# A Strassen scheme for the first channel product of a retention and gated MLP kernel

**Profiler page.** The page is one execution under the profiler, slowest core; times in us unless marked ns, Lnnn a source line. Parts: engine busy times, 40 slices in busy tenths (PEclk is TensorE's granted clock), DMA queues, the critical chain, the costliest instruction groups (busy, mean ns, idle before and its releaser), DMA issues.

```text
span 484.0 us, 7201 instructions
## 1 busy us (share of the span) xinstructions
PE 475.5 (98%) x2744; PEld 405.7 (84%) x2744; DVE 202.4 (42%) x340; ACT 169.6 (35%) x301; POOL 101.9 (21%) x87
## 2 busy tenths in 40 slices
PE   8899989999999999999999999999999999999997
PEld 5688878888888888888888888888888889999997
DVE  4888886322326543222322541222321775521530
ACT  2534465323336424323333422323331652221212
POOL 2544531232222211232222111232222040000000
PEclk9999999999999999999999999999999999999999
DMA  8999952500000000000000005000002000011003
GB/s 283 373 292 322 323 221 98 250 0 0 0 1 1 0 1 0 0 0 0 0 1 2 0 1 216 12 0 0 0 0 88 0 1 1 1 65 66 0 1 130
DMA packets 8150, 33.30 MB, mean 69 GB/s; under 512 B 832, under 2 KB 2496, under 8 KB 5824
## 3 DMA queue, kind: packets, MB, share of 16 engines
q1 hardware_dynamic: 7712, 32.46, 18.2%
q10 hardware_dynamic: 416, 0.53, 0.3%
HBM read 29.84 MB, written 3.15 MB: 68 GB/s over the span
## 4 chain that ended last, share of the span: by engine, by line
PE 92%; DMA 4%; DVE 1%; SPq 1%; issue 0%; ACT 0%; DVEq 0%
PE bank L1042 10%; PE bank L954 9%; PE bank L955 9%; PE bank L956 9%; PE bank L943 9%; PE bank L944 9%; PE bank L945 9%; PE bank L1057 7%; DMA w2raw<-w 3%; PE bank L968 2%; PE bank L973 2%; PE bank L969 2%; PE bank L1000 2%; PE bank L999 2%; PE bank L998 2%; PE bank L826 2%
## 5 line engine op out<-in xcount | busy, mean ns | idle before, releaser
L340 POOL TENSOR_TENSOR w2l<-w2raw,w2h 128x512 fp32r<-128x512 f32 x48 | 63.7, 1327 | 214.7 <-ACT w2h L445 214.7
L682 DVE SCALAR_TENSOR_TENSOR hl<-bank,hh 128x512 fp32r<-128x512 f32 x48 | 33.2, 691 | 168.1 <-ACT hh L451 168.1
L943 PE MATMUL bank<-uth,w1h 128*128 128x512 f32 x192 | 74.9, 390 | 1.3 <-DVE utl L672 1.3
L945 PE MATMUL bank<-uth,w1l 128*128 128x512 f32 x192 | 74.7, 389 | 0.0
L944 PE MATMUL bank<-utl,w1h 128*128 128x512 f32 x192 | 74.7, 389 | 0.0
L954 PE MATMUL bank<-hh,w2h 128*128 128x512 f32 x192 | 74.7, 389 | 0.0
L955 PE MATMUL bank<-hl,w2h 128*128 128x512 f32 x192 | 74.7, 389 | 0.0
L956 PE MATMUL bank<-hh,w2l 128*128 128x512 f32 x192 | 74.7, 389 | 0.0
L451 ACT ACTIVATE hh<-bank 128x512 fp32r<-128x512 f32 x48 | 28.7, 598 | 89.0 <-PE bank L945 89.0
L445 ACT ACTIVATE w2h<-w2raw 128x512 fp32r (+1 forms) x48 | 30.2, 630 | 67.6 <-PE bank L956 66.3
L943 PEld LDWEIGHTS bank<-uth,w1h 128*128 128x128 f32 x192 | 36.0, 188 | 8.9 <-issue 1.5
(11 more groups left out here) (89 smaller groups left out, 679.8 us busy)
## 6 DMA issues: line engine op xcount, KB each, us to landing
att<-attn SPq DMA_DIRECT2D x7, 1152.0 KB, 7.8
w1raw<-w SPq DMA_DIRECT2D x4, 1024.0 KB, 7.8
w2raw<-w SPq DMA_DIRECT2D x4, 1024.0 KB, 9.2
att<-attn SPq DMA_DIRECT2D x10, 384.0 KB, 5.1
out_T<-stage SPq DMA_DIRECT2D x7, 384.0 KB, 2.3
winraw<-w_in SPq DMA_DIRECT2D x1, 2048.0 KB, 11.4
wsp_raw<-w_sp SPq DMA_DIRECT2D x1, 1920.0 KB, 7.4
tab<-decay SPq DMA_DIRECT2D x7, 258.0 KB, 4.1
```

Of the source, the lines that this page charges most:

```text
L340: nc.gpsimd.tensor_tensor(w2l[k][:, :], w2raw[:, f, :], raw(w2h[k])[:, :], ALU.subtract).then_inc(w2_lo, 1)
L682: nc.vector.scalar_tensor_tensor(out=hl[k][:, :], in0=hid_ps[k][:, :], scalar=0.0, in1=raw(hh[k])[:, :], op0=ALU.max, op1=ALU.subtract).th ...
L943: mm(hid_ps[k][:, :], w1h[k][:, s], uth[t % 2][:, c, :], start=(c == 0), stop=False)
L945: m = mm(hid_ps[k][:, :], w1l[k][:, s], uth[t % 2][:, c, :], start=False, stop=(c == CT - 1))
```

**Old kernel.**

| what | value |
|---|---|
| median of 3 runs | 485.77 us |
| the profiled execution, own time | 485.74 us |
| its span in the trace | 484.0 us |
| PE (matmul) busy | 475.5 us, 98% |
| DVE (VectorE) busy | 202.4 us, 42% |
| ACT (ScalarE) busy | 169.6 us, 35% |
| POOL (GpSimd) busy | 101.9 us, 21% |
| share of PE in the chain that ended last | 92% |
| granted TensorE clock | 1.0 |
| read from and written to HBM | 29.84 MB, 3.15 MB |

**Reference program.**

```python
# attention: 2 batches x 8 heads, 768 tokens, head size 64
state = gamma * state + k[t] (outer) v[t];  y[t] = scale * q[t] @ state
# first block: 2 x 768 tokens, d = 512, f = 2048
h = (x.transpose(0, 2, 1) @ U @ V).transpose(0, 2, 1)
u = x + h
x = u + np.maximum(u @ w_ch1, 0.0) @ w_ch2
# second block: d_ff = 1024
h = np.maximum(x @ w_in, 0.0);  u, v = h[..., :512], h[..., 512:]
v_s = w_spatial @ normalise(v) + b_spatial
out = (u * v_s) @ w_out
```

**Change tried.** The two blocks of `f`, the two halves of `d` and the two halves of a token tile (256 tokens each) form a 2 x 2 by 2 x 2 block product, and it is computed with seven products of sums of blocks. A product (`product(n, q)`) is 2 channel blocks x 3 matmuls of 256 columns, so a pair of f blocks takes 42 matmuls of 256 columns where it took 24 of 512. `n` counts pairs of f blocks (8 per tile, 24 in all). The sums of weight blocks (4 per pair, `weight_sums`) are formed on VectorE, the token sums (4 per tile, `token_sum`) on GpSimd; every operand is rounded and its rest taken (`round_w1`, `rest_w1`, `round_b`, `rest_b`). ScalarE copies three of the products out of PSUM (`copy_pr`), VectorE adds them to others (`sum_c`), and one block stays in PSUM. The raw channel weights no longer lie in SBUF: two pieces of 512 KB of each are loaded ahead, for every token tile again. The split tokens `bh`, `bl` exist once. `in_proj` is split into groups placed between products. Attention takes the four items of batch 0 first, then those of batch 1, and the first weight and token sums are made during it. Loops with a counter register are written out. The spatial weights are loaded after the last product, not during the third tile. The diff is cut to its core.

```diff
+        S_OF = {2: 1, 3: 0, 4: 2, 5: 3}
+        T_OF = {2: 1, 3: 0, 4: 2, 6: 3}
+
+        def w_block(k, i, j):
+            return w1raw[k][:, i, 2 * P * j:2 * P * (j + 1)]
+
+        def w_operand(k, q):
+            if q in S_OF:
+                return wsum[:, S_OF[q], :]
+            return {0: w_block(k, 0, 0), 1: w_block(k, 0, 1), 6: w_block(k, 1, 1)}[q]
+
+        def u_block(t, i, j):
+            return u[:, 2 * i:2 * i + 2, t * TW + j * HT:t * TW + (j + 1) * HT]
+
+        def tsum(t):
+            return tsum_late if t else tsum_early
+
+        def b_operand(t, q):
+            if q in T_OF:
+                return tsum(t)[:, T_OF[q], :, :]
+            return {0: u_block(t, 0, 0), 1: u_block(t, 1, 0), 5: u_block(t, 1, 1)}[q]
+
         block = ctx.enter_context(nc.Block())
-
-
-
...
+            for i in range(NI - 2):
+                k = i % 2
+                sp.wait_ge(sc_done, 2 * i + 2)
+                sp.wait_ge(k_decayed, i + 1)
+                sp.wait_ge(q_decayed, i + 1)
+                load_qk(i + 2, k)
+                sp.wait_ge(y_done, 2 * i + 2)
+                load_tab(i + 2, k)
+                load_v(i + 2, k)
+                if i == 0:
+                    load_w1(0)
+                elif i == 3:
+                    load_w1(1)
+                elif i >= 4:
+                    load_w2(i - 4)
             sp.wait_ge(u_done, 2 * NI)
-            for q in range(2, 4):
-                sp.dma_start(w2raw[:, 4 * q:4 * q + 4, :], w2[:, 4 * q:4 * q + 4, :]).then_inc(w2b_loaded, 16)
...
+            for n in range(2, NN):
+                sp.wait_ge(w1_lo, NQ * (n - 1))
+                load_w1(n)
+                sp.wait_ge(w2_lo, 2 * (n - 1))
+                load_w2(n)
+            sp.wait_ge(pr_done, NQ * NN)
...
+            decays(0)
+            for i in range(NI):
+                mask_b(i)
+                if i < NI - 1:
+                    decays(i + 1)
+                if i == 1:
+                    pool.wait_ge(vraw_loaded, 16)
+                    pool.wait_ge(v_hi, 1)
+                    pool.wait_ge(k_decayed, i + 2)
+                    nc.gpsimd.tensor_tensor(vst[R:2 * R, :], vraw[R:2 * R, :], raw(vst)[R:2 * R, :],
+                                            ALU.subtract).then_inc(v_lo, 1)
+                    pool.wait_ge(v_lo, 1)
+                elif i == 2:
+                    first_weight_sums()
+                elif i == 3:
+                    first_weight_rest(range(0, 4))
+                elif i == 4:
+                    first_weight_rest(range(4, NQ))
+                elif i == 5:
+                    token_sum(0, 0)
+                    token_sum(0, 1)
+                elif i == 6:
+                    token_sum(0, 2)
+                    token_sum(0, 3)
+            first_token_rest(range(NQ))
+
+                for j in range(NP):
+                    n = t * NP + j
+                    if n:
+                        rest_w2(n - 1, 1)
+                    if t and j == 1:
+                        rstds(t - 1)
+                    rest_w2(n, 0)
+                    if t < NT - 1 and 3 <= j <= 6:
+                        token_sum(t + 1, j - 3)
+            rest_w2(NN - 1, 1)
...
+            def copy_pr(n, s):
+                dst, q = ((p1, 0), (p16, 2), (p5, 3))[s]
+                act.wait_ge(pr_done, NQ * n + q + 1)
+                if n:
+                    act.wait_ge(c_sum, 3 * n)
+                src = pr_ps[n % 2][:, 0:HT] if s < 2 else pr_ps[1 - n % 2][:, HT:TW]
+                nc.scalar.activation(dst[:, :], src, ACT.Copy).then_inc(pr_copied, 1)
+
+            def relu_hid(n, s):
+                k = n % 2
+                if n >= 2:
+                    act.wait_ge(ch2_done, 2 * n - 2)
+                if s == 0:
+                    act.wait_ge(c_sum, 3 * n + 2)
+                    dst, src = hh[k][:, 1, HT:TW], c22[:, :]
+                elif s == 1:
+                    act.wait_ge(c_sum, 3 * n + 3)
+                    dst, src = hh[k][:, 0, :], c1[:, :]
+                else:
+                    act.wait_ge(pr_done, NQ * n + NQ)
+                    dst, src = hh[k][:, 1, 0:HT], pr_ps[k][:, 0:HT]
+                nc.scalar.activation(dst, src, ACT.Relu).then_inc(hid_hi, 1)
...
+            round_b(0, range(4, NQ))
             xn_copy(NI - 1, 0)
+
             for t in range(NT):
+                for j in range(NP):
+                    n = t * NP + j
+                    final = j == NP - 1 and t < NT - 1
+                    copy_pr(n, 0)
+                    if n == 0:
+                        xn_copy(NI - 1, 1)
+                    if n:
+                        round_w2(n - 1, 1)
+                    if t and j == 1:
+                        relu_in(t - 1, range(0, 2))
+                    round_w1(n + 1, range(0, 2))
+                    if final:
+                        round_b(t + 1, range(0, 1))
+                    copy_pr(n, 1)
+                    if n == 0:
+                        p_round(NI - 1)
+                    if t and j == 1:
+                        relu_in(t - 1, range(2, 3))
+                    round_w1(n + 1, range(2, 4))
+                    if final:
+                        round_b(t + 1, range(1, 3))
+                    copy_pr(n, 2)
+                    if t and j == 1:
+                        relu_in(t - 1, range(3, 4))
+                    round_w1(n + 1, range(4, 6))
+                    if final:
+                        round_b(t + 1, range(3, 4))
+                    if t and j == 0:
+                        round_x2(t - 1, range(0, 2))
+                    relu_hid(n, 0)
+                    if t and j == 1:
+                        relu_in(t - 1, range(4, 5))
+                    round_w1(n + 1, range(6, 7))
+                    if final:
+                        round_b(t + 1, range(4, 5))
+                    if t and j == 0:
+                        round_x2(t - 1, range(2, 4))
+                    relu_hid(n, 1)
+                    if t and j == 1:
+                        relu_in(t - 1, range(5, 6))
+                        relu_hid(n, 2)
+                        relu_in(t - 1, range(6, 8))
+                        round_w2(n, 0)
+                    else:
+                        round_w2(n, 0)
+                        relu_hid(n, 2)
+                    if final:
+                        round_b(t + 1, range(5, 7))
+                    if t == 0 and 3 <= j <= 6:
+                        round_win(j - 3)
+            round_w2(NN - 1, 1)
+            round_x2(NT - 1, range(CT))
...
+            def weight_sums(n, ss):
+                if n >= NN:
+                    return
+                k = n % 2
+                for s in ss:
+                    a, b, op = ((w_block(k, 1, 0), w_block(k, 1, 1), ALU.add),
+                                (wsum[:, 0, :], w_block(k, 0, 0), ALU.subtract),
+                                (w_block(k, 0, 0), w_block(k, 1, 0), ALU.subtract),
+                                (w_block(k, 0, 1), wsum[:, 1, :], ALU.subtract))[s]
+                    if s == 0:
+                        dve.wait_ge(w1_loaded[k], 16 * (n // 2) + 16)
+                        dve.wait_ge(w1_lo, NQ * n)
+                    if s == 1 or s == 3:
+                        dve.wait_ge(w_sum, 4 * n + (s + 1) // 2)
+                    nc.vector.tensor_tensor(wsum[:, s, :], a, b, op).then_inc(w_sum, 1)
+
+            def rest_w1(n, qs):
+                if n >= NN:
+                    return
+                k = n % 2
+                for q in qs:
+                    dve.wait_ge(w1_hi, NQ * n + q + 1)
+                    nc.vector.tensor_tensor(w1cl[k][:, q, :], w_operand(k, q), raw(w1ch[k])[:, q, :],
+                                            ALU.subtract).then_inc(w1_lo, 1)
+
+            def rest_b(t, qs):
+                for q in qs:
+                    dve.wait_ge(b_hi, NQ * t + q + 1)
+                    nc.vector.tensor_tensor(bl[:, q, :, :], b_operand(t, q), raw(bh)[:, q, :, :],
+                                            ALU.subtract).then_inc(b_lo, 1)
+
+            def sum_c(n, s):
+                x, z, y = pr_ps[n % 2][:, 0:HT], pr_ps[1 - n % 2][:, 0:HT], pr_ps[1 - n % 2][:, HT:TW]
+                q, copied, o, a, b = ((1, 1, c1[:, 0:HT], p1, z), (4, 3, c22[:, :], p5, x),
+                                      (5, 2, c1[:, HT:TW], p16, y))[s]
+                dve.wait_ge(pr_copied, 3 * n + copied)
+                dve.wait_ge(pr_done, NQ * n + q + 1)
+                if n and s == 0:
+                    dve.wait_ge(hid_lo, 3 * n)
+                nc.vector.tensor_tensor(o, b, a[:, :], ALU.add).then_inc(c_sum, 1)
+
+            def rest_hid(n, s):
+                k = n % 2
+                dve.wait_ge(hid_hi, 3 * n + s + 1)
+                o, x, hi = ((hl[k][:, 1, HT:TW], c22[:, :], raw(hh[k])[:, 1, HT:TW]),
+                            (hl[k][:, 0, :], c1[:, :], raw(hh[k])[:, 0, :]),
```

(219 more changed lines are left out.)

686 lines of the change are left out of this document (263 added, 423 removed).

**Effect.** The kernel now needs 5.0% more time.

With the change the kernel took 510.52 us (median; 509.68 to 511.66) against 485.91 us before (485.32 to 486.08) on the same chip: a ratio of 1.050, 95% interval 1.048 to 1.053. It is 24.6 us slower where 3 us faster was forecast.

A forecast was written before the change was run, and what follows sets the result against it. TensorE was taken to bound the kernel where the change acts, the channel stage. Matmul gain, start wait, first pair, tile changes and attention gave 485.8 - 11 - 1.3 + 3 + 5 + 1.5 = 483 us, range 476 to 493.

The forecast's parts named there:

- Every pair gains 0.46 us of TensorE time, 11 us in all: Channel stage, first product: 42 matmuls of 256 columns (5.0 us) replace 24 of 512 (5.4 us), in 24 pairs.
- In the steady pairs VectorE's 7.1 us hide behind 10.4 us of TensorE: Channel stage: fourteen added 256-column operations and about 1.5 us of hidden-layer rests per pair cost no time in steady state.
- The strongest way to be slower: Channel stage: 256-column matmuls take 0.15 us in long runs, or copies and sums stall each pair; near 515 us.
- 502 us had been named: Channel stage: the total if the chain of copies and sums stalls each pair by only 0.8 us.
- The stalls cost 3 us at the start, 2.5 at each change of tile and 1.5 in attention: First pair, two token-tile changes and attention: extra vector work does not hide there, adding 3, 5 and 1.5 us.
- The one wait it named at a change of tile: Pair after each token-tile change: its second product waits for all hidden rests, 2.5 us lost each.
- 0.40 us was taken for a 256-column operation: VectorE in the channel stage: estimate from 0.55 us for 384 columns and 0.71 for 512.
- Attention loses 1.5 us, by GpSimd's new sums: Attention: GpSimd's new sums, 1.37 us for 512 columns, can delay masks and decays, 1.5 us.

**Why the prediction was wrong.**

The main cause of the measured 24.6 us: the operands and results of the seven products pass through VectorE, ScalarE and GpSimd, and in the first two pairs and at the two changes of token tile this work comes too late, for the larger part by its order in the queues and for the rest by its quantity, so TensorE waits, and runs at half its clock around the waits. That costs 32.0 us of a stage of 351.5 us (the 319.5 us that its matmuls need, by the time before less the gain, taken from it) and eats a real gain of 9.1 us. It is shown by runs: with the rests of the split weights and tokens taken over 8 columns on VectorE and GpSimd, the hidden rests taken first, and `w_in` loaded later, but with every matmul in place, the kernel took 486.0 us instead of 510.5. With all the work kept and only its order and place mended it took 493.3 us.

- *Every pair gains 0.46 us of TensorE time, 11 us in all.* Right in mechanism, a little too large: 256-column matmuls follow at 0.118 us through the whole stage (0.71 us for six), and a pair takes 10.53 us instead of 10.9; 0.38 us a pair, 9.1 us. The forecast had 10.4 us for a pair: among the short ones a 512-column matmul comes to about 0.232 us, not 0.226.
- *In the steady pairs VectorE's 7.1 us hide behind 10.4 us of TensorE.* Right: TensorE has no idle time there. The 7.1 us were too few: VectorE was busy 9.5 us a pair in the first tile, where it also takes the rests of `w_in`, and 7.7 and 8.0 us in the two later ones.
- *The strongest way to be slower is a matmul at 0.15 us, or a stall in each pair.* Wrong, though a time of that size came out (502 us had been named): between 92 and 155 us TensorE has no idle time. The loss is all in a few pairs. That the total came near 515 us is luck.
- *The stalls cost 3 us at the start, 2.5 at each change of tile and 1.5 in attention.* This is the step that failed: the places were right, the price was 10.5, about 10.7 each, and 3.3 us. The one wait it named at a change of tile, for the hidden rests, was right in size (2.4 us). At nothing stood a second wait there, for GpSimd's rests of the second weights (3.5 us at the first change, 3.7 at the second), and the half clock. Four things were not in it, and they add up less than one by one, since each wait has several causes behind one another:
  - *Two engines at one access.* 0.40 us was taken for a 256-column operation, from rows in which VectorE mostly had SBUF to itself. With two SBUF operands beside a GpSimd operation it ends only after that one: 1.52 us beside one of 1.29. Two such meetings in every pair raised the mean of two groups to 0.79 and 0.84 us; with GpSimd's rests cut to 8 columns they took 0.42, and the kernel 497.7 us. By the Trainium skill (SBUF — State Buffer, "Who interferes with whom") an operation of two SBUF tensors contends with GpSimd's reads. By the Trainium skill (SBUF — State Buffer, "Summary: rules for kernel authors") the later one is blocked until the first is done; the trace agrees (0.28 us from the end of GpSimd's, issued first, to the end of VectorE's). It does not show the reverse so simply: GpSimd's operation at 162.07 us lasted 2.61 us, through three VectorE operations and not one.
  - *The clock.* The forecast did not count it. TensorE ends a matmul group at 161.9 us, waits until 164.8, runs on at full rate, and from 166.3 its 512-column matmuls stand 0.43 us apart instead of 0.23, until about 169.8; the mean clock is 0.76 in the 21 us at the start and 0.91 in the 37 us at each change. Between its two levels, 2.4 and 1.2 GHz, each such stretch costs half its length, by those means at most 11.7 us in the three (an estimate: 21 x 0.24 and twice 37 x 0.09), beside 18.9 us of idle time. With the waits filled by idle matmuls the clock was 1.0 throughout and the kernel took 502.8 us, its channel stage 5.7 us less. By the Trainium skill (TensorE: Matmul & The Clock Gate, "HAM oscillation — how this bites in real kernels") long waits between bursts of matmuls let the clock fall and the next burst begins at half rate. The trace agrees in part: the clock fell around the long waits, but the bursts at 164.8 and 181.9 us, behind waits of 2.8 and 2.4 us, began at full rate and were halved only some 1.5 us later.
  - *Order in the queues.* The forecast compared sums of work with the time of a pair, and here each engine took its operations in the order written. ScalarE's rounding of the second weights stood behind a relu that waited for VectorE, VectorE's last hidden rest behind a weight rest not needed yet. In another order the same work took 497.7 us.
  - *A transfer that only shows when the rest is mended.* The third pair's `w1` lies behind the 2 MB of `w_in`. In the kernel after TensorE comes too late to notice; with the vector work thinned out it waits 4.7 us for it, and loading `w_in` later took that kernel from 492.3 to 486.0 us. It was part of why no single relief gave more than 13 us.
- *Attention loses 1.5 us, by GpSimd's new sums.* It lost 3.3, and in part by something else: a rest for the spatial factor, moved from VectorE to GpSimd, stood there behind the decays, 2.1 us of wait, with a mean clock of 0.66 in the 5 us behind it. With it put back alone the kernel took 508.3 us. But the end of attention moved by 2 us between executions that had no such edit, and 0.9 us stay unexplained; whether the sums have a part in them is not shown.

How far quantity goes and how far order: with all work kept, and order, load and that rest mended, the kernel took 493.3 us. So about 17 us are order and placement, and about 7.6 us against the kernel before remain, with 8.4 us of waits for VectorE's hidden rests and sums. Whether a better schedule could bring this under the time before was not tried; even the thinned kernel was only level with it, its 327.3 us of channel stage being 7.8 us above the 319.5, of which 5.7 us are waits (2.6 for weight rests, 2.0 for ScalarE's copies, 1.1 for a hidden rest).

**What to carry to other kernels.**

A scheme that trades matmuls for sums of operands is priced at its edges, not in its steady state: here a gain of 0.38 us a pair was real, and three stretches in which the vector queues ran late cost three and a half times as much. Before trading TensorE time for vector time, lay the queue of each helper engine out in order at the first step and at each change of tile, take operations on two SBUF operands at the price they have beside a busy GpSimd (here 1.2 to 1.5 us instead of 0.42), and count the clock: here about 3.5 us at half clock followed each wait of 2.4 to 2.8 us at the changes of tile, and half of that was lost. When each of several reliefs alone brings back the same amount, expect them to be links in one chain, and remove them together before judging the idea.

**What the runs showed of the hardware that was not expected.**

- A GpSimd operation on SBUF operands (1.29 us alone) took 2.61 us, at both changes of tile, beside a row of three VectorE operations on SBUF operands and one that reads PSUM. By the times it got through only with the last: the later engine can lose several turns.
- Eight columns can cost VectorE more than 256: 1.27 us beside a GpSimd operation of 1.30 us, 0.42 us for 256 columns without one.
- Matmuls of 256 columns with a new 128 x 128 weight block each keep 0.118 us over whole pairs; 512 columns take 0.227 us. Halving the width cost only about 4% of the rate. In pairs that mix the two, the 512-column ones come to about 0.232 us ((10.53 - 42 x 0.118) / 24).
